# Weight splits, attention order and feature banks in a fused attention and two feed-forward layers

### Which function is being tuned?

```python
# attention with 4 sink keys and a window of 128; 2 batches, 8 heads, 768 positions, head size 64
scores = np.where(is_sink | in_window, q @ k.T / 8, -1e9)
a = exp(scores - max); a = a / (sum(a) + 1e-9)
x = (a @ v)                      # 1536 tokens x 512
# layer one
h = x @ w_in                     # 512 x 2048
x = np.maximum(0.01 * h, h) @ w_out
# layer two
h = x @ w_in
y = (h * (1 / (1 + np.exp(-h)))) @ w_out
```

### What does the change do?

The input weights of steps 2 to 15 are split by the list at `s - 3` in place of `s - 2` (not before the previous one's step plus one); the output weights stay at `s - 1`. In the step behind a change of block that still has attention (F = 16), TensorE does the scores, the transposes and the attention products first and then `hidden(17)` and `project(16)`; at F = 32, where no attention is left, the order stays as it was. From step 32 on the features of even steps go into `s_ps`, which the scores no longer use, and `hidden` waits for the features of two steps ago to be taken, not of the last one.

```diff
         elif s < FT:
-            at, at_out = s - 2, s - 1
+            at, at_out = s - 3, s - 1
...
+        TWO_H = (NB - 1) * FT
+
+        def h_bank(F):
+            return s_ps if F >= TWO_H and F % 2 == 0 else h_ps
...
             def take_hidden(F):
                 act.wait_ge(h_done, F + 1)
                 wait(act, g_ready, F - 1)
-                nc.scalar.activation(g_f32[:, F % 2, :], h_ps[:, :], ACT.Prelu, alpha=0.01)
+                nc.scalar.activation(g_f32[:, F % 2, :], h_bank(F)[:, :], ACT.Prelu, alpha=0.01)
                 wait(act, y_done, F - 1)
-                nc.scalar.activation(g[:, 0, F % 2, :], h_ps[:, :], ACT.Prelu, alpha=0.01).then_inc(h_taken, 1)
+                nc.scalar.activation(g[:, 0, F % 2, :], h_bank(F)[:, :], ACT.Prelu, alpha=0.01).then_inc(h_taken, 1)
...
                 if half == 0:
                     pe.wait_ge(win_ready, split_of[F] + 1)
-                    wait(pe, h_taken, F)
+                    wait(pe, h_taken, F - 1 if F >= TWO_H else F)
                     if F == 0:
                         pe.wait_ge(s_read, S_FOUR)
+                    if F == TWO_H:
+                        pe.wait_ge(s_read, 2 * NPAIR)
...
-                        ins = mm(h_ps[:, :], win[:, split_slot[split_of[F]], wp, c * P:(c + 1) * P],
+                        ins = mm(h_bank(F)[:, :], win[:, split_slot[split_of[F]], wp, c * P:(c + 1) * P],
...
                 if a < NPAIR:
                     scores(2 * a)
-                if not turns(F):
+                turned = turns(F - 1)
+                if not turns(F) and not turned:
                     hidden(F + 1, 0)
                 if a in turned_in:
                     turn_half(turned_in[a])
-                if not turns(F):
+                if not turns(F) and not turned:
                     hidden(F + 1, 1)
                 if a < NPAIR:
                     scores(2 * a + 1)
+                if turned:
+
+                    if a <= NPAIR:
+                        turn_pair(a - 1)
+                    if a in turned_in:
+                        weigh_half(turned_in[a])
+                    hidden(F + 1, 0)
+                    hidden(F + 1, 1)
+                    project(F, 0)
+                    project(F, 1)
+                    continue
                 project(F, 0)
```

### What did one profiled run look like?

The page is one execution under the profiler, slowest core; times in us unless marked ns, Lnnn a source line. Parts: engine busy times, 40 slices in busy tenths (PEclk is TensorE's granted clock), DMA queues, the critical chain, the costliest instruction groups (busy, mean ns, idle before and its releaser), DMA issues.

```text
span 638.5 us, 10225 instructions
## 1 busy us (share of the span) xinstructions
PE 618.7 (97%) x3652; PEld 520.0 (81%) x3652; DVE 348.7 (55%) x738; ACT 318.3 (50%) x683; POOL 111.3 (17%) x159
## 2 busy tenths in 40 slices
PE   9979999898999999999999999999999999999997
PEld 5767777677778888887887888999989898989896
DVE  4853444444434455422278356867686767665662
ACT  5763454545544655432344355646464645544432
POOL 3431122222222414115057200000000000000000
PEclk9999999899999999999999999999999999999999
DMA  4622237243421322213088653343444644445301
GB/s 155 230 88 67 83 92 190 77 138 100 119 51 35 100 82 79 89 34 107 1 278 293 212 180 124 120 154 126 147 139 134 207 133 148 138 141 206 118 1 67
DMA packets 25697, 79.52 MB, mean 125 GB/s; under 512 B 3248, under 2 KB 3376, under 8 KB 25648
## 3 DMA queue, kind: packets, MB, share of 16 engines
q1 hardware_dynamic: 25264, 78.80, 38.1%
q10 hardware_dynamic: 384, 0.07, 0.1%
HBM read 70.47 MB, written 8.39 MB: 123 GB/s over the span
## 4 chain that ended last, share of the span: by engine, by line
PE 88%; DVE 6%; issue 3%; ACT 2%; POOL 0%; ACTq 0%; DVEq 0%; POOLq 0%
PE y_ps L1193 21%; PE h_ps L1116 20%; PE y_ps L1137 16%; PE s_ps L1145 8%; PE h_ps L1145 8%; PE t_ps L1145 3%; PE o_ps L1078 3%; PE t_ps L1046 2%; DVE win L787 2%; PE s_ps L1026 1%; PE s_ps L1009 1%; DVE g L798 1%; DVE wout L793 1%; PE y_ps L985 1%; ACT wout L585 1%
## 5 line engine op out<-in xcount | busy, mean ns | idle before, releaser
L1116 PE MATMUL h_ps<-x,win 128*128 128x512 f32 x576 | 147.6, 402 | 10.7 <-DVE win L787 5.6
L1137 PE MATMUL y_ps<-g,wout 128*128 128x512 f32 x576 | 147.5, 396 | 0.6 <-PE o_ps L1078 0.6
L1193 PE MATMUL y_ps<-wout,g 128*128 128x512 f32 x576 | 139.7, 391 | 0.0
L1116 PEld LDWEIGHTS h_ps<-x,win 128*128 128x128 f32 x576 | 106.3, 191 | 34.0 <-DVE win L787 6.9
L1193 PEld LDWEIGHTS y_ps<-wout,g 128*128 128x128 f32 x576 | 104.8, 188 | 20.4 <-issue 0.4
L1137 PEld LDWEIGHTS y_ps<-g,wout 128*128 128x128 f32 x576 | 103.8, 188 | 21.1 <-issue 1.8
L793 DVE TENSOR_TENSOR wout<-w_raw,wout 128x512 fp32r<-128x512 f32 x84 | 58.0, 691 | 58.4 <-ACT wout L585 58.4
L591 ACT ACTIVATE g_f<-h_ps 128x512 f32<-128x512 f32 x48 | 28.6, 597 | 100.4 <-PE h_ps L1116 100.4
L554 ACT ACTIVATE prob<-sm,neg_max 128x260 f32<-128x260 f32 (+1 forms) x96 | 47.0, 491 | 61.6 <-DVE neg_max L744 60.8
L744 DVE CUSTOM_DVE_ANT_0 sm<-s_ps,mask 128x260 f32<-128x260 f32 (+1 forms) x68 | 27.6, 406 | 65.0 <-PE s_ps L1026 50.0
L648 ACT ACTIVATE g_f<-c_sum 128x512 f32<-128x512 f32 x24 | 15.2, 633 | 83.5 <-DVE c_sum L851 83.5
(11 more groups left out here) (130 smaller groups left out, 873.0 us busy)
## 6 DMA issues: line engine op xcount, KB each, us to landing
w_sums<-w_sums SPq DMA_DIRECT2D x32, 640.0 KB, 4.0
w_raw<-w SPq DMA_DIRECT2D x36, 512.0 KB, 3.5
w_raw<-w SPq DMA_DIRECT2D x48, 384.0 KB, 3.0
qk_raw<-qk SPq DMA_DIRECT2D x24, 260.0 KB, 4.9
stage<-w SPq DMA_DIRECT2D x8, 512.0 KB, 5.1
v<-vt SPq DMA_DIRECT2D x12, 256.0 KB, 4.0
y<-qk_raw SPq DMA_DIRECT2D x12, 256.0 KB, 3.9
qk_raw<-qk_first SPq DMA_DIRECT2D x5, 520.0 KB, 3.9
```

The lines of the kernel that those rows point to most:

```text
L1116: ins = mm(h_ps[:, :], win[:, split_slot[split_of[F]], wp, c * P:(c + 1) * P], x[:, xp, c, tokens(F)], start=(c == 0 and wp == HI and xp = ...
L1137: ins = mm(y_ps[d][:, :], wout[:, split_slot[split_of[F]], wp, d * P:(d + 1) * P], g[:, gp, F % 2, :], start=(first and wp == HI and gp == ...
L1193: ins = mm(y_ps[d][:, :], g2[:, q % 2, gp, at, d % 2 * P:(d % 2 + 1) * P], wout[:, slot, wp, :], start=(first and wp == HI and gp == HI), ...
```

### What were the times without the change?

| | before |
|---|---|
| runs | 637.7, 643.85, 640.05 us |
| median | 640.05 us |
| the profiled execution, its own time | 640.42 us |
| its span | 638.5 us |
| mean granted clock | 0.993 |
| PE busy | 618.7 us, 97% |
| DVE busy | 348.7 us, 55% |
| ACT busy | 318.3 us, 50% |
| idle time of PE before `h_ps` L1116 | 10.7 us |

### Did it help?

The edit saved 0.7% of the run time.

| | before | after |
|---|---|---|
| median of 14 runs | 638.75 us | 633.81 us |
| range | 636.72 to 643.85 | 633.07 to 636.83 |
| profiled execution, its span | 638.5 us | 631.3 us |
| PE busy | 618.7 us, 97% | 616.5 us, 98% |

The ratio of the runs is 0.993, with a 95% interval from 0.9913 to 0.9947: some 4.5 us less, 3.4 to 5.6 by the interval.

The account below looks back on a forecast made before the run. TensorE was taken to bound the stretch that the change touches, so only its waits count: 640.05 - 5.6 - 1.0 + 2.0 - 1.5 = 634 us, with 0.5 us for reappearing waits 634.5 us, range 630.5 to 639.5.

Parts of the forecast that it names:

- the 5.6 us of idle time: Block one: TensorE's waits for the split of the input weights, 7 places, would go with the earlier split; 5.6 us off.
- 1 us of clock that came back behind the longest wait: Block one: six matmuls there took 2.80 us, elsewhere 1.63; another 1 us may come back.
- the 2 us forecast: Change to block two: attention first waits bare for copies, 2.5 + 0.9 us in place of 1.03 and some 0.3; adds 2 us.
- 1.25 us from the wait between the first two hidden products of block three: Start of block three: with the second bank this wait goes; 1.25 us off.
- 0.25 us from a later one: Block three, wait of 0.95 us before 342.03: most turns into a wait for the split features; 0.25 us won.
- the 0.5 us kept for waits that reappear: Whole sum, no place named: 0.5 us added for waits that reappear, from 634 to 634.5 us.
- Slower through later waits: ScalarE and VectorE pace block one, wins return as waits; bare 3.4 us lower the clock; 642 us, no chance of its own.

### Why the forecast of 634.5 us was right, and where its terms were off

**The main cause of the gain is the earlier split of the input weights in block one: 6.7 us.** Alone it gave a kernel of 632.0 us against 638.0 us, ratio 0.9898. Between steps 4 and 16 of block one (a step makes one tile of 128 features) the kernels with the early split took 91.8 us in all three profiles; those with the late split took 98.5 us at full clock in three profiles and 100.1 us with a fall of the clock in the two of the kernel before. The forecast took the 5.6 us of idle time that the waits table showed, 5.3 us of them in this stretch. The other 1.4 us stand in PE's busy time, 91.9 us against 90.5 for the same matmuls: 0.23 us for each of the six waits. A matmul that follows another directly starts before that one's end (the second hidden product of block three at 291.32 us, the first ends at 288.60 + 2.88 = 291.48), and one behind a wait does not. These ends are modelled by the profile; the 6.7 us do not hang on them. The mechanism held; the term was too small.

**The forecast counted 1 us of clock that came back behind the longest wait.** In the kernel before TensorE ran at 0.5 of full clock from 118.6 to 121.4 us, and six matmuls took 2.80 us; the stretch lost 1.6 us by it (100.1 against 98.5). But with only the second bank added, the same wait of 1.71 us was followed by six matmuls in 1.66 us at full clock. And the clock of the kernel before does not fall in every run: of 30 more runs 14 had a mean granted clock of 0.999 or 1.0, where the two profiled executions have 0.993. So it is a real part, 1.6 us, of the 7.2 us between the two profiled executions, and not a gain that the early split can be credited with in each run. The 5.6 and the 1 us of the forecast come to 6.6 us, close to the 6.7 us of block one, by luck: the 1 us stands for the clock, and the runs show in its place what each wait costs beyond its idle time.

**The order at the change of block costs more than the 2 us forecast.** The forecast named its mechanism: with attention first, the transposes wait bare for ScalarE's copy and VectorE's, 2.5 and 0.9 us; measured were 2.47 and 0.80 us, 3.3 us in place of 1.0 before. With dummy matmuls in these waits the stretch took 14.8 us against 12.5, so 2.3 us are bare. What was missing from the sum is the clock, which stood only among the reasons for a slower kernel: TensorE fell to 1.2 GHz behind the waits, for 1.6 us more in the changed kernel (16.4 us) and 2.9 us more with the new order alone (17.7 us). None of the 14 runs of the changed kernel had a mean clock above 0.995; with the old order put back it was 0.995 to 1.0. Nothing comes back in block two, which from step 18 to 32 takes 103.6 us, 100% busy, in every kernel, with attention early or late. The changed kernel without this order ran in 630.95 us, ratio 0.9874 where the change as made has 0.993: the order gave away 3.6 us by the ratios, 2.9 by the medians. By the profiles it is 2.0 us, for 3.9 were lost at the change of block and 1.5 less were taken in block three, of which more below.

**The second bank gave what was forecast, 1.5 us, but not quite where.** The forecast had 1.25 us from the wait between the first two hidden products of block three and 0.25 us from a later one. Steps 32 to 34, the first place, took 8.16 us with the bank and 9.71 us without, 1.55 us, in every profile; at the second a wait of 0.95 us became one of 0.83 us, and the rest of the block got 0.1 us shorter. Alone the bank measured a ratio of 0.9966.

**What the forecast lacks** is a further 1.5 us from step 34 to layer two (76.2 against 77.7 us). With the bank but the old order the same piece took 77.6 us, with the early split alone 76.8, with the new order alone 78.9 us. So it moves by up to 2.7 us with parts of the change that do not touch it. The traces show what moves there: GpSimd's sums of the weights fall on other operations of VectorE, whose split of the features takes 0.68 us when free and up to 1.81 us beside them. With the bank alone one such split took 1.78 us and the next 1.22, and TensorE waited 0.83 us for that one; with the new order alone three waits for the features or their split came to 1.75 us; in the changed kernel there was no wait. Why the sums land differently was not tried and stays open.

**The sum.** By terms at their measured size: -6.7 (split) - 1.55 (bank) + 3.9 (order with its clock, as in the changed kernel) = -4.35 us, near the ratio's 4.5 us. This agreement is in part luck, since the sum leaves out the 1.5 us of block three, the 0.2 us lost ahead of step 4 and the fall in block one, which only some runs of the kernel before have; with the three it comes to -7.25 us, the distance of the two profiled executions. The forecast had -5.6 - 1.0 + 2.0 - 1.5 + 0.5 = -5.6, a gain some 1 us larger than the ratio's, mostly because the order cost 1.9 us more than its term, of which the 0.5 us kept for waits that reappear made up a part. The forecast started from 640.05 us, and the kernel before had a median of 638.75 us in 14 runs: counted from there it would have said 633.2 us, and 633.8 were measured.

**Slower through later waits**, the way to 642 us that the forecast allowed for: ScalarE and VectorE do not set the pace of block one. With the early split alone TensorE was idle there for 1.26 us in place of 6.6, so the idle time won did not return later in the block. One wait did grow ahead of it, that of the first hidden product for GpSimd, from 1.8 to 2.3 us in all three kernels with the early split; why was not tried.

### What carries over to other kernels?

An operand that can be made ready a step early, at no cost in buffers, should be: look for a short wait that recurs in every step, and count more than its idle time for each (here 0.2 us more). An engine kept busy during another's copies must not be given work that depends on those very copies: here attention first meant waiting bare for them, 2.3 us, and a lower clock behind it. Test the parts of a combined change singly; this one would have been about 3 us better without its middle part. And before a difference of 1 or 2 us in one stretch is put down to the change, compare the granted clock of the two stretches and look for another kernel that has the same piece: here the clock alone moved one by 1.6 us, and a shift of phase between GpSimd and VectorE another by up to 2.7 us.

### What did the runs show of the hardware?

**VectorE beside GpSimd.** The split of the input weights that caused the longest wait took 1.78 us; others of the same shape took 0.69 us. Timeline of the kernel before:

```profile
115.03 1.26 POOL L473 TENSOR_TENSOR q_st<-qk_raw,q_st 64x512 fp32r<-64x512 f32 x1 [4.07 <-ACT q_st L565]
115.07 1.78 DVE L787 TENSOR_TENSOR win<-w_raw,win 128x512 fp32r<-128x512 f32 x1
```

GpSimd's operation started 0.04 us ahead, and the split ended 0.56 us behind its end: about as if it had waited for GpSimd and then run. The Trainium skill, page "SBUF — State Buffer", section "Who interferes with whom", says that a VectorE instruction with two inputs in SBUF contends with a GpSimd instruction that reads SBUF. This trace agrees: both of the split's inputs are in SBUF, and it took 1.78 in place of 0.69 us.

**The clock of TensorE.** A wait of 1.71 us was followed by a granted clock of 0.5 in one kernel and of 1.0 in another, whose instructions up to there are the same (2.80 against 1.66 us for six matmuls); waits of 2.47 and 0.80 us in a row brought it down in the profiles of both kernels that had them bare, and nine dummy matmuls laid into them kept it at 1.0. Nor is it fixed by the kernel: 30 more runs of the kernel before had mean granted clocks from 0.993 to 1.0, and those at 0.999 or above were 2.9 us shorter, by the medians, than those at 0.995 or under. The two profiled executions of it, both at 0.993, fell at the same place. The Trainium skill, page "TensorE: Matmul & The Clock Gate", section "What's actually happening", says that the hardware judges TensorE's activity in windows that run on freely and do not start anew with the kernel. Falls that differ behind equal waits, and from run to run of one kernel, agree with that; no run here shows where such a window lay.
